# Second MLP layer of a fused attention and MLP kernel: four token groups of 512 and one of 256 in place of six of 384, without loops

### What does this kernel compute?

```python
def _moe2_ref(x, w1, w2, w3, w_out):
    h = np.maximum(np.maximum(x @ w1, x @ w2), x @ w3)
    return (h @ w_out).astype(np.float32)
# x (2304, 512); w1, w2, w3 (512, 768); w_out (768, 512), all float32
```

### Which lines change?

The second layer goes through its tokens in groups of 512, 512, 512, 512 and 256. A hidden block has matmuls of 512 columns in the first four groups and of 256 in the last, so there are 5 x 216 of them in place of 6 x 216. The output projection still has 18 token tiles of 18 matmuls, now four tiles in a group and two in the last. The tiles for the high part of x (two), for both parts of the maximum, for the copy and for the running maximum grow to 512 columns. The loops of TensorE, ScalarE and VectorE over groups become written-out code; the first layer and the stores keep theirs. The order inside a group and the waits are as they were, with their counts for the new groups. The core of the diff, with the functions of ScalarE and VectorE left out whose operands get the width `w` in the same way:

```diff
+    CT = 4 * P
+    CW = [min(CT, TOKENS - c) for c in range(0, TOKENS, CT)]
+    NC = len(CW)
+    TILES = [w // P for w in CW]
...
-                    x2_hi = [sb(c_, f"x2_hi{i}", [P, KC, GT], F32R) for i in range(2)]
-            m_hi = sb(c_, "m_hi", [P, FB2, GT], F32R)
-            m_lo = sb(c_, "m_lo", [P, FB2, GT], F32R)
+                    x2_hi = [sb(c_, f"x2_hi{i}", [P, KC, CT], F32R) for i in range(2)]
+            m_hi = sb(c_, "m_hi", [P, FB2, CT], F32R)
+            m_lo = sb(c_, "m_lo", [P, FB2, CT], F32R)
...
-            def three(g, f, par, first):
+            def three(g, f):
+                par, w = g % 2, CW[g]
...
-                    dst = ps[:, 3 * (f % 2) + i, 0:GT]
+                    dst = ps[:, 3 * (f % 2) + i, 0:w]
                     for c in range(KC):
-                        pe.matmul(dst, w_hi[f][:, i, c, :], x2_hi[par][:, c, :], start=(c == 0), stop=False)
-                        pe.matmul(dst, w_lo[f][:, i, c, :], x2_hi[par][:, c, :], start=False, stop=False)
-                        mm = pe.matmul(dst, w_hi[f][:, i, c, :], x2_lo[:, c, bass.ds(g * GT, GT)], start=False, stop=(c == KC - 1))
+                        pe.matmul(dst, w_hi[f][:, i, c, :], x2_hi[par][:, c, 0:w], start=(c == 0), stop=False)
+                        pe.matmul(dst, w_lo[f][:, i, c, :], x2_hi[par][:, c, 0:w], start=False, stop=False)
+                        mm = pe.matmul(dst, w_hi[f][:, i, c, :], x2_lo[:, c, CT * g:CT * g + w], start=False, stop=(c == KC - 1))
...
-                for i in range(3):
-                    last(g, i, first, final)
+                for i in range(TILES[g]):
+                    t = sum(TILES[:g]) + i
+                    bank = 6 + t % 2
+                    if t >= 2:
+                        pe.wait_ge(y_copied, t - 1)
...
-            group_c(0, 0, 0)
-            group_c(1, 1, 1)
-            with pe.Fori(1, NG // 2) as pair:
-                g = 2 * pair
-                group_c(g, 0, None)
-                group_c(g + 1, 1, None)
-            lasts(NG - 1, False, True)
+            for g in range(NC):
                 pe.wait_ge(x2_hi_ready, g + 1)
                 pe.wait_ge(x2_lo_ready, g + 1)
-                three(g, 0, par, known == 0)
-                if known != 0:
-                    lasts(g - 1, known == 1)
+                three(g, 0)
+                if g > 0:
+                    lasts(g - 1)
                 for f in range(1, FB2):
-                    three(g, f, par, known == 0)
+                    three(g, f)
+            lasts(NC - 1, True)
```

More of the change, by code:

```diff
@@ L170, in attention_and_mlp @@
                 if f == 0:
-                    x2_hi = [sb(c_, f"x2_hi{i}", [P, KC, GT], F32R) for i in range(2)]
-            m_hi = sb(c_, "m_hi", [P, FB2, GT], F32R)
-            m_lo = sb(c_, "m_lo", [P, FB2, GT], F32R)
+                    x2_hi = [sb(c_, f"x2_hi{i}", [P, KC, CT], F32R) for i in range(2)]
+            m_hi = sb(c_, "m_hi", [P, FB2, CT], F32R)
+            m_lo = sb(c_, "m_lo", [P, FB2, CT], F32R)
         spare = stage[:, NST * STEP:]
-        h1c, mx = spare[:, 0:GT], spare[:, GT:2 * GT]
-        y = [spare[:, 2 * GT + DM * i:2 * GT + DM * (i + 1)] for i in range(2)]
+        h1c, mx = spare[:, 0:CT], spare[:, CT:2 * CT]
+        y = [spare[:, 2 * CT + DM * i:2 * CT + DM * (i + 1)] for i in range(2)]
         s_loaded = sem("s_loaded")
@@ L660, in _ @@
             second(NG - 1, own=range(0, 4))
-            def three(g, f, par, first):
-                if first:
+            def three(g, f):
+                par, w = g % 2, CW[g]
+                if g == 0:
                     pe.wait_ge(w_hi_ready, f + 1)
                     pe.wait_ge(w_lo_ready, f + 1)
-                if not (first and f < 2):
+                if g > 0 or f >= 2:
                     pe.wait_ge(mx_done, FB2 * g + f - 1)
-                if first and f == 1:
+                if g == 0 and f == 1:
@@ L678, in three @@
                     mm.then_inc(hh_done, 1)
[L680 to L693, removed]
@@ L695, in lasts @@
-            def lasts(g, first, final=False):
+            def lasts(g, final=False):
                 if not final:
                     pe.wait_ge(m_lo_done, FB2 * (g + 1))
-                for i in range(3):
-                    last(g, i, first, final)
-            def group_c(g, par, known):
+                for i in range(TILES[g]):
[3 more added lines that the diff above has]
+                        pe.wait_ge(y_copied, t - 1)
+                    for f in range(FB2):
+                        if final and i == 0:
+                            pe.wait_ge(m_lo_done, FB2 * g + f + 1)
+                        cols = slice(P * i, P * (i + 1))
+                        pe.matmul(ps[:, bank, :], m_hi[:, f, cols], wo2_hi[f][:, :], start=(f == 0), stop=False)
+                        pe.matmul(ps[:, bank, :], m_hi[:, f, cols], wo2_lo[f][:, :], start=False, stop=False)
+                        mm = pe.matmul(ps[:, bank, :], m_lo[:, f, cols], wo2_hi[f][:, :], start=False, stop=(f == FB2 - 1))
+                    mm.then_inc(y_done, 1)
@@ L998, in w_high, with x2_high @@
                 act.activation(wo2_hi[f][:, :], src[:, WB:STEP], ACT.Copy).then_inc(w_hi_ready, 1)
-            def x2_high(g, par, known):
-                if known is None:
+            def x2_high(g):
+                if g >= 2:
                     act.wait_ge(hh_done, 3 * FB2 * (g - 1))
-                act.activation(x2_hi[par][:, :, :], xT[:, :, bass.ds(g * GT, GT)], ACT.Copy).then_inc(x2_hi_ready, 1)
+                act.activation(x2_hi[g % 2][:, :, 0:CW[g]], xT[:, :, CT * g:CT * g + CW[g]], ACT.Copy).then_inc(x2_hi_ready, 1)
@@ L1005, in copy_h1 @@
             def copy_h1(g, f):
                 n = FB2 * g + f
-                if not (isinstance(n, int) and n == 0):
+                if n > 0:
                     act.wait_ge(max2_done, n)
                 act.wait_ge(hh_done, 3 * n + 1)
[L1010 to L1014, removed]
+                act.activation(h1c[:, 0:CW[g]], ps[:, 3 * (f % 2), 0:CW[g]], ACT.Copy).then_inc(h1_copied, 1)
@@ L1015, in m_high @@
+            def m_high(g, f):
+                if f == 0 and g > 0:
+                    act.wait_ge(y_done, sum(TILES[:g]))
                 act.wait_ge(mx_done, FB2 * g + f + 1)
[L1016 to L1023, removed]
+                act.activation(m_hi[:, f, 0:CW[g]], mx[:, 0:CW[g]], ACT.Copy).then_inc(m_hi_done, 1)
@@ L1025, in _, with copy_ys @@
+            def copy_ys(g):
+                for i in range(TILES[g]):
+                    t = sum(TILES[:g]) + i
+                    act.wait_ge(y_done, t + 1)
+                    if t >= 2:
+                        act.wait_ge(y_stored[t % 2], 8 * (t - t % 2))
+                    act.activation(y[t % 2], ps[:, 6 + t % 2, :], ACT.Copy).then_inc(y_copied, 1)
             act.wait_ge(h_done, 3 * NG)
             w_high(0)
-            x2_high(0, 0, 0)
+            x2_high(0)
             w_high(1)
@@ L1029, in _ @@
             act.wait_ge(x2_stored, KC * NG)
[L1031 to L1035, removed]
+            for g in range(NC):
                 for f in range(FB2):
                     copy_h1(g, f)
-                    if f == 0 and known != 0:
-                        copy_ys(g - 1, 1 - par, known == 1)
-                    if known == 0 and f + 2 < FB2:
+                    if f == 0 and g > 0:
+                        copy_ys(g - 1)
+                    if g == 0 and f + 2 < FB2:
@@ L1041, in group_c @@
                         w_high(f + 2)
[L1042 to L1053, removed]
@@ L1054, in _ @@
-            copy_ys(NG - 1, 1, False)
+                    m_high(g, f)
+                    if f == 2 and g + 1 < NC:
+                        x2_high(g + 1)
+            copy_ys(NC - 1)
         @block.vector
@@ L1234, in w_low, with x2_low @@
                 dve.tensor_tensor(wo2_lo[f][:, :], src[:, WB:STEP], f32(wo2_hi[f][:, :]), ALU.subtract).then_inc(w_lo_ready, 1)
-            def x2_low(g, par):
+            def x2_low(g):
                 dve.wait_ge(x2_hi_ready, g + 1)
[L1239 to L1243, removed]
+                cols = slice(CT * g, CT * g + CW[g])
+                dve.tensor_tensor(x2_lo[:, :, cols], xT[:, :, cols], f32(x2_hi[g % 2][:, :, 0:CW[g]]), ALU.subtract).then_inc(x2_lo_ready, 1)
@@ L1244, in three @@
+            def three(g, f):
+                n, w = FB2 * g + f, CW[g]
                 dve.wait_ge(h1_copied, n + 1)
                 dve.wait_ge(hh_done, 3 * n + 2)
-                if not (first and f == 0):
+                if n > 0:
                     dve.wait_ge(m_lo_done, n)
-                dve.tensor_tensor(mx, ps[:, 3 * (f % 2) + 1, 0:GT], h1c, ALU.max).then_inc(max2_done, 1)
+                dve.tensor_tensor(mx[:, 0:w], ps[:, 3 * (f % 2) + 1, 0:w], h1c[:, 0:w], ALU.max).then_inc(max2_done, 1)
@@ L1249, in three @@
                 dve.wait_ge(hh_done, 3 * n + 3)
                 dve.wait_ge(max2_done, n + 1)
```

(16 more changed lines are left out.)

### Where does the old version spend its time?

The page is one execution under the profiler, slowest core; times in us unless marked ns, Lnnn a source line. Parts: engine busy times, 40 slices in busy tenths (PEclk is TensorE's granted clock), DMA queues, the critical chain, the costliest instruction groups (busy, mean ns, idle before and its releaser), DMA issues.

```text
span 734.3 us, 12544 instructions
## 1 busy us (share of the span) xinstructions
PE 707.2 (96%) x4248; PEld 657.8 (90%) x4248; DVE 391.2 (53%) x700; ACT 320.4 (44%) x765; POOL 253.0 (34%) x284
## 2 busy tenths in 40 slices
PE   3899999998999999999999999999999999999998
PEld 3789998887887898989898999989999899899996
DVE  7999999999868556363535446303113132032120
ACT  3899998898865334242414415112112121121211
POOL 8767778988888464343102000000000000000000
PEclk9999999999999999999999999999999999999999
DMA  6577776778576140900000031010000000100101
GB/s 184 167 205 223 192 200 187 195 191 226 128 173 137 44 87 19 240 1 1 1 1 1 0 115 58 1 44 1 12 31 1 29 14 1 43 0 0 43 0 43
DMA packets 57718, 59.47 MB, mean 81 GB/s; under 512 B 23060, under 2 KB 44692, under 8 KB 57652
## 3 DMA queue, kind: packets, MB, share of 16 engines
q1 hardware_dynamic: 57684, 59.02, 29.9%
HBM read 44.15 MB, written 10.10 MB: 74 GB/s over the span
## 4 chain that ended last, share of the span: by engine, by line
PE 73%; DVE 7%; issue 5%; POOL 5%; ACT 4%; DMA 2%; SPq 2%; DVEq 0%; POOLq 0%; ACTq 0%
PE ps L675 10%; PE ps L676 10%; PE ps L677 10%; PE ps L593 5%; PE ps L595 5%; PE ps L594 5%; PE ps L519 4%; PE ps L521 3%; PE ps L520 3%; PE ps L692 3%; PE ps L691 3%; PE ps L690 3%; DVE nmax L1087 3%; DVE q_a L1080 3%; ACT probs L875 2%
## 5 line engine op out<-in xcount | busy, mean ns | idle before, releaser
L677 PE MATMUL ps<-x_lo,w_hi 128*128 (+1 forms) x432 | 144.4, 334 | 0.0
L675 PE MATMUL ps<-x_hi,w_hi 128*128 128x384 f32 x432 | 144.3, 334 | 0.0
L676 PE MATMUL ps<-x_hi,w_lo 128*128 128x384 f32 x432 | 144.3, 334 | 0.0
L875 ACT ACTIVATE probs<-ps,nmax 128x576 f32<-128x576 f32 (+4 forms) x160 | 82.7, 535 | 6.6 <-DVE nmax L1087 6.5
L485 PE MATMUL ps<-ident,probs 128*128 128x128 f32 x480 | 75.7, 282 | 8.6 <-DVE pt_lo L1094 5.5
L1094 DVE TENSOR_TENSOR pt_lo<-ps,pt_hi 128x512 fp32r<-128x512 f32 (+1 forms) x128 | 78.3, 652 | 7.6 <-ACT pt_hi L885 4.5
L675 PEld LDWEIGHTS ps<-x_hi,w_hi 128*128 128x128 f32 x432 | 81.1, 188 | 0.2
L676 PEld LDWEIGHTS ps<-x_hi,w_lo 128*128 128x128 f32 x432 | 81.1, 188 | 0.2
L677 PEld LDWEIGHTS ps<-x_lo,w_hi 128*128 128x128 f32 x432 | 81.1, 188 | 0.0
L467 PE MATMUL ps<-k_a,q_a 128*128 128x288 f32 (+2 forms) x192 | 62.7, 335 | 12.9 <-POOL qk_b L748 10.8
L885 ACT ACTIVATE pt_hi<-ps 128x512 fp32r<-128x512 f32 (+1 forms) x128 | 69.7, 573 | 11.3 <-PE ps L485 9.2
(11 more groups left out here) (100 smaller groups left out, 1454.5 us busy)
## 6 DMA issues: line engine op xcount, KB each, us to landing
qk_raw<-in_qk_dram SPq DMA_DIRECT2D x32, 576.0 KB, 4.4
xT<-halves SPq DMA_DIRECT2D x32, 144.0 KB, 2.4
xb_dram<-halves SPq DMA_DIRECT2D x32, 144.0 KB, 2.4
xb<-xb_dram SPq DMA_DIRECT2D x24, 192.0 KB, 3.6
rinvB<-rsum_dram SPq DMA_DIRECT2D x24, 192.0 KB, 4.5
stage<-in_moe_w_dram SPq DMA_DIRECT2D x18, 256.0 KB, 4.6
out_dram<-stage SPq DMA_DIRECT2D x18, 256.0 KB, 2.0
v_raw<-in_v_dram SPq DMA_DIRECT2D x32, 128.0 KB, 3.7
```

The lines of the kernel that those rows point to most:

```text
L675: pe.matmul(dst, w_hi[f][:, i, c, :], x2_hi[par][:, c, :], start=(c == 0), stop=False)
L676: pe.matmul(dst, w_lo[f][:, i, c, :], x2_hi[par][:, c, :], start=False, stop=False)
L677: mm = pe.matmul(dst, w_hi[f][:, i, c, :], x2_lo[:, c, bass.ds(g * GT, GT)], start=False, stop=(c == KC - 1))
L875: act.activation(dst, SCORES[c], ACT.Exp, bias=nmax[par][:, c:c + 1], accum_out=sums_all[:, c, bass.ds(t, 1)]).then_inc(exp_done, 1)
```

### How fast was the old version?

| what | value |
|---|---|
| median of the runs | 735.61 us |
| profiled execution, its time | 736.17 us |
| its span in the profile | 734.3 us |
| TensorE (PE) matmuls busy | 707.2 us, 96% of the span |
| VectorE (DVE) busy | 391.2 us, 53% |
| ScalarE (ACT) busy | 320.4 us, 44% |
| PE busy from 433 to 476 us / 500 to 540 us / 660 to 700 us | 43.00 / 40.00 / 40.00 us |
| DVE busy, ACT busy from 500 to 540 us | 9.49 us, 7.54 us |
| PE idle before L675, L676, L677 (page, all of the run) | 0.0 us each |
| granted TensorE clock | 1.0 of full speed in every stretch |

### Faster or slower?

The edit saved 0.59% of the run time.

In five runs of each, the changed kernel took 732.03 us (731.73 to 732.64) and the kernel before 736.48 us (734.86 to 736.96): a ratio of 0.9941, with a 95% interval of 0.9925 to 0.9957, or 4.45 us less. In a second comparison on another occasion it took 732.89 us against 735.63 us, 0.9962 (0.9948 to 0.9976), or 2.7 us less. The profiled execution of the change took 731.73 us and has a span of 729.9 us, 4.4 us under the 734.3 us of before.

The account below looks back on a forecast made before the run. TensorE, issuing second-layer matmuls without idle time, was taken as the bound: hidden blocks go from 224.6 us to 195.9 + 25.9 = 221.8 us, 2.8 us less, giving 732.8 us, range 731.7 to 734.5 us.

Parts of the forecast that it names:

- The fixed cost per matmul: Second layer's matmul starts on TensorE: 0.417 ns per column plus about 13 ns per matmul at any width, 120 ns at 256 columns.
- The size: Second layer's hidden blocks: from 224.6 us to 221.8 us, 2.8 us less, all on the path; output projection unchanged.
- The loops: Second layer's group loops: writing them out gives nothing; output projections follow by 49.75 us written out, 49.74 us looped.
- No new waits: Second layer: new waits unlikely; narrow group's block lasts 4.3 us, its five chain operations under 0.56 us each.
- The slower rival: Second layer's 256-column matmuls held at 188 ns, adding 14.7 us, ending at 747.5 us; slower by over 0.2% had chance 0.05.

### Why was the prediction right, and where it was thin?

**The main cause.** The forecast was 732.8 us, 2.8 us less than before. The second layer was bound by TensorE, which starts matmuls without a pause, and each costs about 13 ns beyond its columns. The change leaves the columns and takes 216 of 1296 matmuls out of the hidden blocks, and the layer became 3.2 us shorter (295.05 us in place of 298.23 us). With the new widths and the loops kept, the kernel was 3.1 us faster than before (ratio 0.9959, 0.9947 to 0.9972); with the loops written out and the old widths it was not faster (1.0009, 0.9998 to 1.002). One group of 512 and seven of 256, 432 matmuls more than before, took 6.3 us more (layer 5.6 us more, or 13.0 ns for each matmul).

**The fixed cost per matmul.** It was read from two distances between matmul starts, 173.3 ns at 384 columns and 226.7 ns at 512: 0.417 ns for a column and 13 ns beside, so 120 ns at 256. Measured after: 226.7 ns and 120.0 ns. This step held to the nanosecond. The Trainium skill, in "TensorE: Matmul & The Clock Gate", section "Back-to-back issue gap", gives a gap of N/2.4 + 2.5 ns for an isolated matmul at the full clock, that is 215.8 ns at 512 columns. This trace, in which a weight load stands before every matmul, has 226.7 ns, and the measurement decides. As an estimate, by that page's 2.5 ns the change would have been worth 216 x 2.5 ns = 0.5 us, and not the 3.2 us that the layer shows.

**The size.** The forecast was 2.8 us, all of it in the hidden blocks. The layer became 3.2 us shorter, in both traces of the change. About 0.1 us of the difference is rounding: with 173.33 and 226.67 ns the same sum gives 2.9 us. The other 0.3 us is a term that the sum left out, the change from one width to another. Before, 1296 x 173.33 + 323 x 226.67 ns is 297.85 us from the first start to the last, and the trace has 298.23 us, 0.38 us more. After, 864 x 226.67 + 216 x 120 + 323 x 226.67 ns is 294.97 us, and the trace has 295.05 us, 0.08 us more. The groups show where: with six groups of 384 written out, the output projections of successive groups began 49.75 us apart, and 216 x 173.33 + 54 x 226.67 ns is 49.68 us; groups of 512 begin theirs 65.28 us apart, and 288 x 226.67 ns is 65.28 us. So a group of 384, whose output projection has 512 columns, has about 0.07 us more, and one with a single width nothing. The output starts (timeline of PE), first with six groups written out, then after the change:

```profile
476.34 0.39 PE L698 MATMUL ps<-wo_hi,m_hi 128*128 128x512 f32 x1
...
526.09 0.39 PE L698 MATMUL ps<-wo_hi,m_hi 128*128 128x512 f32 x1
```

```profile
488.38 0.39 PE L698 MATMUL ps<-wo_hi,m_hi 128*128 128x512 f32 x1
...
553.66 0.39 PE L698 MATMUL ps<-wo_hi,m_hi 128*128 128x512 f32 x1
```

Six such groups make about 0.4 us, and the change keeps less than 0.1 us of it. This is worked out from the traces and was not tried by itself.

**The measured time of the first comparison.** It was 732.03 us for 732.8 us forecast, but its gain of 4.45 us is more than the layer's 3.2 us. The rest is not shown to be an effect of the change: in its two traces the second layer starts at 431.2 and at 432.3 us, and in a second comparison the gain was 2.7 us, with the kernel before 0.85 us faster than in the first and the changed one 0.86 us slower. Of why executions differ ahead of the layer, only places were seen (a DMA in attention, 1.6 us against 0.4 us of waiting, and the first layer's wait for its rounded input, 1.3 us against 0.5 us); the cause stays open.

**The loops.** The forecast gave writing them out no price, and it has none: with six groups of 384 the layer takes 298.2 us with them and without.

**No new waits.** The forecast that TensorE would have no new waits was right for the change, but only half argued, and in part lucky. The reasoning looked at the chain of copy, maxima and parts in a block of the narrow group (4.3 us), which stands last. It didn't look at the first group, where ScalarE and VectorE also round the weights of a coming block in the same queue. That work has a period of 5.9 us with 256 columns, measured with nine groups of 256, and once in the group it is longer, where the tokens of the next group are rounded too. With the same five groups and the narrow one first, that longer period was 7.7 us, TensorE's matmuls waited 4.5 us in all, the layer took 300.3 us in place of 295.1 us, and the kernel was slower than before by 0.5% (0.34% to 0.66%). The change escapes since its first group is a wide one, with 36 x 226.7 ns = 8.2 us for a block. The kernel before had almost no margin there: its second maxima came 6.35 us apart (440.14, 446.49, 452.85 us) against the 6.24 us of a block of TensorE, and only the two blocks of lead kept TensorE from waiting. VectorE's timeline, kernel before:

```profile
440.14 0.56 DVE L1251 TENSOR_TENSOR stage<-ps,stage 128x384 f32<-128x384 f32 x1
...
446.49 0.56 DVE L1251 TENSOR_TENSOR stage<-ps,stage 128x384 f32<-128x384 f32 x1
```

**The slower rival.** Matmuls of 256 columns held at the 188 ns that a weight load shows in the profile would have ended at 747.5 us. It didn't occur: the weight loads still show 187 to 192 ns, and the matmuls start 120.0 ns apart. A weight load's shown length isn't the distance that it forces.

### What carries over to other kernels?

Where TensorE is issue after issue without idle time, read the distance between starts at two widths; the line through them gives the fixed cost per matmul, and regrouping to the widest width is worth that cost times the matmuls removed, here 13 ns x 216. Put a narrow remainder group where nothing else shares the queues of the engines that feed it: the same five groups gain 2.7 us with the narrow one last and lose 3.5 us with it first. And when a measured gain exceeds what the changed stage shows in the trace, take a second trace of the same kernel before looking for a cause.

### What did the runs show of the hardware?

In these traces the fixed cost of a matmul is seen only at the full clock. In the stretch at a granted clock of 0.50 (nine groups of 256) matmuls of 256 columns start 2.35 us / 11 = 213.6 ns apart (459.68 to 462.03 us), which is 256 columns at 1.2 GHz and nothing more; at 1.00 they take 120.0 ns, 13.3 ns over the 106.7 ns of their columns at 2.4 GHz. The Trainium skill, "TensorE: Matmul & The Clock Gate", section "Wait — 56ns, not 53.3ns?", says that a fixed cost shows only at the higher clock. The trace agrees with that, with 13.3 ns where the page has about 2.5 ns.

The rows of that stretch, timeline of PE in the kernel with nine groups of 256:

```profile
458.37 0.36 PE L680 MATMUL ps<-x_hi,w_hi 128*128 128x256 f32 x1 [2.28 <-DVE stage L1234]
...
459.25 0.41 PE L680 MATMUL ps<-x_hi,w_hi 128*128 128x256 f32 x1
459.47 0.41 PE L681 MATMUL ps<-x_hi,w_lo 128*128 128x256 f32 x1
459.68 0.41 PE L682 MATMUL ps<-x_lo,w_hi 128*128 128x256 f32 x1
459.89 0.41 PE L680 MATMUL ps<-x_hi,w_hi 128*128 128x256 f32 x1
...
462.03 0.41 PE L681 MATMUL ps<-x_hi,w_lo 128*128 128x256 f32 x1
```

The clock fell at about 459 us, after waits of 1.3 us (to 451.54 us) and 2.3 us (to 458.37 us). Waits of 1.3 and 3.2 us in the kernel with the narrow group first brought no such stretch in its profiled execution, so the waits alone don't decide it. Nor do they bring it every time: the mean clock over a whole execution was 0.997 to 0.998 in three of five executions with nine groups of 256 and 1.000 in two; with the narrow group first it was 0.995 to 0.998 in eight of ten and 1.000 in two. Of 35 executions of the kernel before, which has no such waits in this layer, three had 0.998.
